# Sink attention before two expert stages: q, k and v laid out by the host, 8 sink columns in place of 32, one more unit of lookahead

## The diff under test

The host now hands over q and k with D on the partitions (k with the first 8 keys already repeated ahead of each key tile from the third on), v with its two heads side by side, and the sinks' rows of v spread over 128 partitions. TensorE no longer turns q and k, and ScalarE no longer copies them. The window of a unit is 128 columns in the first tile of a pair, 256 in the second and 264 in the other four. The 2 x 16 columns around the sinks are turned by one VectorE transpose in blocks of 32 and spread to 128 columns by one GpSimd product; the first two units of a pair have no sink product. The mask gives a minimum of negated scores that the exponential takes as its bias. Scores run three units ahead, `pT` and its bank are double, the probabilities of unit n+1 are turned before the values of unit n, and the sums are inverted for three units at once. The 96 units are written out without loops; the scatters of a batch are spread between the sinks' products on GpSimd; only 8 tiles of `y_sorted` are cleared, not 32.

```diff
 P = 128
-def build_program(nc, q, k, v, n_sink, window, modality_id, w_gate, modality_bias, w1, w2,
+SK = 8
...
-    HALF = 2 * QT
     NUNITS = PAIRS * QT
-    SK = 32
-    STEP = P + SK
-    KW = QT * (P + SK)
+    UPB = PPB * QT
+    KW = QT * P + (QT - 2) * SK
     WIN = 2 * P + SK
+    SROWS = 32
+    SBLK = SROWS // 2
...
+        def key_at_col(j):
+            return P * j + SK * max(j - 1, 0)
         def win_at(t):
-            return STEP * max(t - 1, 0)
-        def key_tile(t):
-            return max(t - 1, 0)
+            return key_at_col(max(t - 1, 0))
+        def win_of(t):
+            return (P, 2 * P, WIN)[min(t, 2)]
+        def key_tiles(t):
+            return (t,) if t == 0 else (t - 1, t)
+        def sinks_until(n):
+            return (n // QT) * (QT - 2) + max(n % QT - 2, 0)
...
+            def load_qk(g):
+                sp.dma_start(qT[g % 2][:, :], q_t[g, :, :]).then_inc(qk_loaded[g % 2], 16)
+                sp.dma_start(kT[g % 2][:, :], k_t[g, :, :]).then_inc(qk_loaded[g % 2], 16)
+            def load_v(g):
+                sp.dma_start(v_in[g % 2][:, :, :], v_p[g, :, :, :]).then_inc(v_loaded[g % 2], 16)
+                sp.dma_start(v_sink[g % 2][:, :], v_s[g, :, :]).then_inc(v_loaded[g % 2], 16)
+            for g in range(2):
+                load_qk(g)
+                load_v(g)
...
+            for g in range(2, PAIRS):
+                sp.wait_ge(qk_free, g - 1)
+                load_qk(g)
+                sp.wait_ge(values_done, QT * (g - 1))
+                load_v(g)
+                dst, src, loaded = between[g - 2]
                 sp.dma_start(dst, src).then_inc(loaded, 16)
...
+            def spread_sinks(n):
+                if n > 2:
+                    pool.wait_ge(sinks_spread, sinks_until(n))
+                pool.wait_ge(sinks_turned, sinks_until(n) + 1)
+                pool.tensor_tensor(sink_cols[n % 2][:, :, :],
+                                   sinkT[n % 2][:, None, :].broadcast_to([P, P // SROWS, SROWS]),
+                                   own_block[:, :, None].broadcast_to([P, P // SROWS, SROWS]), ALU.mult
+                                   ).then_inc(sinks_spread, 1)
+            def scatter(b, t):
+                if t == 0:
+                    pool.wait_ge(pos_ready, b + 1)
+                pool.indirect_dma_start(
+                    out=x_sorted[:, :],
+                    out_offset=bass.IndirectOffsetOnAxis(ap=pos[:, b * QT + t:b * QT + t + 1], axis=0),
+                    in_=x_rows[:, b % 2, t, :], in_offset=None).then_inc(x_scattered, 16)
+            for n in range(NUNITS):
+                if n % QT >= 2:
+                    spread_sinks(n)
+                b, c = divmod(n, UPB)
+                if b and 13 <= c < 13 + QT:
+                    scatter(b - 1, c - 13)
+            for t in range(QT):
+                scatter(B - 1, t)
...
-            def turn_qk(par, g, j):
...
+            def scores(n):
+                g, t = divmod(n, QT)
+                if t == 0:
+                    pe.wait_ge(qk_loaded[g % 2], 32 * (g // 2) + 32)
                 for hd in range(2):
-                    pe.matmul(bank[2 * (t % 2) + hd][:, 0:WIN], qT[par][D * hd:D * hd + D, t * P:(t + 1) * P],
-                              kT[par][D * hd:D * hd + D, win_at(t):win_at(t) + WIN], start=True, stop=True
+                    rows = slice(D * hd, D * hd + D)
+                    pe.matmul(bank[2 * (n % 2) + hd][:, 0:win_of(t)], qT[g % 2][rows, t * P:(t + 1) * P],
+                              kT[g % 2][rows, win_at(t):win_at(t) + win_of(t)], start=True, stop=True
                               ).then_inc(scores_ready, 1)
-            def to_row(n, hp):
+            def turn_probs(n):
+                t = n % QT
+                pe.wait_ge(exp_done, n + 1)
+                for hd in range(2):
+                    for w in range(len(key_tiles(t))):
+                        col = (len(key_tiles(t)) * hd + w) * P
+                        at = w * (win_of(t) - P)
+                        mm = pe.transpose(bank[(4, 7)[n % 2]][:, col:col + P], probs[n % 2][:, hd, at:at + P], ident[:, :])
+                mm.then_inc(probs_turned, 1)
+            def to_row(n):
                 pe.wait_ge(oT_kept, n + 1)
-                pe.matmul(bank[5][:, P:P + PW], oT[:, :], to_rows[:, hp, :], start=True, stop=True).then_inc(rows_ready, 1)
...
+                pe.wait_ge(rows_kept, n + 1)
+                pe.matmul(bank[5][:, 0:PW], oT[:, :], to_rows[:, n // QT % PPB, :], start=True, stop=True
+                          ).then_inc(rows_ready, 1)
+            def values(n):
+                g, t = divmod(n, QT)
+                tiles = key_tiles(t)
                 if t == 0:
-                    pe.wait_ge(v_loaded[par], 32 * (g - par) + 64)
-                pe.wait_ge(sink_kept, n + 1)
+                    pe.wait_ge(v_loaded[g % 2], 32 * (g // 2) + 32)
                 pe.wait_ge(pT_kept, n + 1)
-                for hd in range(2):
...
+                for w, tile in enumerate(tiles):
+                    for hd in range(2):
+                        col = (len(tiles) * hd + w) * P
+                        mm = pe.matmul(bank[6][D * hd:D * hd + D, 0:P], v_in[g % 2][:, tile, D * hd:D * hd + D],
+                                       pT[n % 2][:, col:col + P], start=w == 0, stop=t < 2 and w == len(tiles) - 1,
+                                       skip_group_check=True)
+                        if w == hd == 0 and (n + 3) % QT == QT - 1:
+                            mm.then_inc(qk_free, 1)
+                if t >= 2:
+                    pe.wait_ge(sinks_spread, sinks_until(n) + 1)
+                    mm = pe.matmul(bank[6][:, 0:P], v_sink[g % 2][:, :],
+                                   sink_cols[n % 2][:, :, :].rearrange("p a c -> p (a c)"), start=False, stop=True,
+                                   skip_group_check=True)
+                mm.then_inc(values_done, 1)
...
+                for n in range(NUNITS):
+                    if n + 1 < NUNITS:
+                        turn_probs(n + 1)
+                    b, c = divmod(n, UPB)
+                    if b and c == 12:
+                        pe.wait_ge(rows_kept, n)
+                        ranks(b - 1)
+                        pe.wait_ge(ranks_read, b)
+                    if n:
+                        to_row(n - 1)
+                    if n + 3 < NUNITS:
+                        scores(n + 3)
+                    values(n)
+                to_row(NUNITS - 1)
+                pe.wait_ge(rows_kept, NUNITS + 1)
                 ranks(B - 1)
...
-            def keep_qk(par, g, j):
...
+            def exps(n):
+                t = n % QT
+                act.wait_ge(masked_ready, 2 * n + 2)
+                if n >= 2 and (n - 2) % QT >= 2:
+                    act.wait_ge(sinks_turned, sinks_until(n - 2) + 1)
                 for hd in range(2):
-                    last = act.activation(probs[t % 2][:, hd, :], masked[t % 2][:, hd, :], ACT.Exp,
-                                          bias=neg_max[:, t % 2, hd:hd + 1], scale=SCALE,
-                                          accum_out=row_sum[:, t % 2, hd:hd + 1])
+                    last = act.activation(probs[n % 2][:, hd, 0:win_of(t)], masked[n % 2][:, hd, 0:win_of(t)], ACT.Exp,
+                                          bias=row_min[:, n % 2, hd:hd + 1], scale=-1.0,
+                                          accum_out=row_sum[:, t, hd:hd + 1])
                 last.then_inc(exp_done, 1)
-            def unit(n, par, g, t):
+            def keep_pT(n):
+                width = 2 * P * len(key_tiles(n % QT))
                 act.wait_ge(probs_turned, n + 1)
-                act.activation(pT[:, :], bank[4][:, :], ACT.Copy).then_inc(pT_kept, 1)
...
+                act.activation(pT[n % 2][:, 0:width], bank[(4, 7)[n % 2]][:, 0:width], ACT.Copy).then_inc(pT_kept, 1)
...
+                exps(0)
+                exps(1)
+                keep_pT(0)
+                for n in range(NUNITS):
+                    if n + 2 < NUNITS:
+                        exps(n + 2)
+                    if n + 1 < NUNITS:
+                        keep_pT(n + 1)
+                    b, c = divmod(n, UPB)
+                    if b and c == 3:
+                        route(b - 1)
                 route(B - 1)
...
+            def make_mask(t):
+                n = win_of(t)
+                dve.wait_ge(windows_made, t + 1)
+                step(dve.tensor_scalar(rel[:, t, 0:n], key_at[:, t, 0:n], -1.0, query_at[:, t:t + 1], ALU.mult, ALU.add))
+                step(dve.tensor_scalar(kept[:, t, 0:n], rel[:, t, 0:n], 0.0, None, ALU.is_ge))
+                step(dve.tensor_scalar(rel[:, t, 0:n], rel[:, t, 0:n], bounds[:, 1:2], None, ALU.is_lt))
+                step(dve.tensor_tensor(kept[:, t, 0:n], kept[:, t, 0:n], rel[:, t, 0:n], ALU.mult))
+                step(dve.tensor_scalar(rel[:, t, 0:n], key_at[:, t, 0:n], bounds[:, 0:1], None, ALU.is_lt))
```

(147 more changed lines are left out.)

269 lines of the change are left out of this document (64 added, 205 removed).

## The program it belongs to

```python
def _attn_ref(q, k, v, n_sink, window) -> np.ndarray:
    B, H, S, D = q.shape
    scale = 1.0 / np.sqrt(D)
    scores = scale * np.matmul(q, k.transpose(0, 1, 3, 2))
    pos = np.arange(S)
    is_sink = pos[None, :] < int(n_sink)
    rel = pos[:, None] - pos[None, :]
    in_window = (rel >= 0) & (rel < int(window))
    keep = is_sink | in_window
    scores = np.where(keep, scores, -1000000000.0)
    scores = scores - np.max(scores, axis=-1, keepdims=True)
    a = np.exp(scores)
    a = a / (np.sum(a, axis=-1, keepdims=True) + 1e-09)
    return np.matmul(a, v).astype(np.float32)
...
def reference(**kwargs):
...
    attn_out = _attn_ref(**attn_kwargs)
    B, H, S, D = attn_out.shape
    x = np.ascontiguousarray(attn_out.transpose(0, 2, 1, 3)).reshape(B * S, H * D)
    x = _moe_ref(x=x, **moe_kwargs)      # 8 experts, each token to the best one, 512 -> 1024 -> 512
    return _moe2_ref(x=x, **moe2_kwargs) # max of three 512 -> 768, then 768 -> 512
```

## Where the time went without the edit

| what | before |
| --- | --- |
| median of the runs | 1104.14 us |
| span of the profiled execution | 1102.3 us |
| PE busy | 1032.4 us (94%) |
| PEld busy | 810.0 us (73%) |
| DVE busy | 460.4 us (42%) |
| ACT busy | 358.1 us (32%) |
| POOL busy | 69.3 us (6%) |
| DMA | 109777 packets, 82.96 MB, 86433 of the packets under 512 B |
| first PE matmul of the attention / last / first matmul on the experts' rows | 6.09 / 314.46 / 336.51 us |

### One profiled run, no edit

How to read it: one execution, slowest core, us unless ns; L and a number is a source line. 1 busy time by engine, 2 the same in 40 slices (tenths; PEclk the granted TensorE clock), 3 DMA queues, 4 the chain that set the end, 5 groups by cost and what they waited for, 6 DMA issues and landing times.

```text
span 1102.3 us, 17546 instructions
## 1 busy us (share of the span) xinstructions
PE 1032.4 (94%) x5634; PEld 810.0 (73%) x5634; DVE 460.4 (42%) x1659; ACT 358.1 (32%) x844; POOL 69.3 (6%) x111
## 2 busy tenths in 40 slices
PE   5999999999946999998999995899999999999998
PEld 3666666666635888886888874688888888888887
DVE  5667767667667222225222235521231312223021
ACT  3666666666653111114111123312121121212111
POOL 2000100200220000000000001301010010000000
PEclk9999999999977999998999998899999999999999
DMA  7475665554426211113311111302010020000101
GB/s 118 121 191 132 160 184 146 157 144 101 139 78 208 88 38 48 43 42 115 114 38 48 38 38 38 96 1 77 1 58 19 0 76 0 25 14 1 39 1 39
DMA packets 109777, 82.96 MB, mean 75 GB/s; under 512 B 86433, under 2 KB 86433, under 8 KB 109729
## 3 DMA queue, kind: packets, MB, share of 16 engines
q1 hardware_dynamic: 95840, 55.59, 18.6%
q0 software_dynamic: 6080, 19.93, 5.9%
q10 hardware_dynamic: 7808, 6.87, 1.9%
HBM read 52.48 MB, written 29.88 MB: 75 GB/s over the span
## 4 chain that ended last, share of the span: by engine, by line
PE 87%; DVE 5%; ACT 4%; issue 2%; DMA 1%; POOL 0%; DVEq 0%; ACTq 0%; POOLq 0%
PE bank L623 21%; PE bank L625 21%; PE bank L624 21%; PE bank L500 4%; PE bank L481 4%; PE bank L520 4%; ACT probs L763 3%; PE bank L475 3%; PE bank L523 3%; PE bank L650 2%; PE bank L488 2%; PE bank L694 1%; DVE masked L1002 1%; PE bank L618 1%; PE bank L502 1%
## 5 line engine op out<-in xcount | busy, mean ns | idle before, releaser
L625 PE MATMUL bank<-yT_hi,m_lo 128*128 128x512 f32 x432 | 168.1, 389 | 0.0
L624 PE MATMUL bank<-yT_lo,m_hi_b 128*128 128x512 f32 x288 | 112.1, 389 | 0.0
L623 PE MATMUL bank<-yT_hi,m_hi_b 128*128 128x512 f32 x288 | 112.1, 389 | 0.0
L1413 DVE TENSOR_TENSOR b_sb<-bank,a_sb 128x512 f32<-128x512 f32 x36 | 24.9, 691 | 187.8 <-PE bank L625 187.8
L763 ACT ACTIVATE probs<-masked,neg_max 128x288 f32<-128x288 f32 x194 | 100.9, 525 | 3.8 <-DVE neg_max L1009 3.8
L1002 DVE CUSTOM_DVE_ANT_0 masked<-bank,masks 128x288 f32<-128x288 f32 x196 | 88.7, 454 | 29.7 <-PE bank L481 29.1
L623 PE MATMUL bank<-w_hi,xT_hi 128*128 128x512 f32 x208 | 85.0, 409 | 9.3 <-DVE w_lo L1281 5.0
L625 PEld LDWEIGHTS bank<-yT_hi,m_lo 128*128 128x128 f32 x432 | 81.1, 188 | 16.7
L623 PE MATMUL bank<-w_hi,hT_hi 128*128 128x512 f32 x208 | 83.7, 402 | 5.1 <-DVE w_lo L1281 5.1
L930 ACT ACTIVATE gT_hi<-g_sb 128x512 fp32r<-128x512 f32 x36 | 22.7, 632 | 200.1 <-DVE g_sb L1416 200.1
L625 PE MATMUL bank<-w_hi,xT_lo 128*128 128x512 f32 x208 | 83.0, 399 | 0.0
(11 more groups left out here) (195 smaller groups left out, 1777.1 us busy)
## 6 DMA issues: line engine op xcount, KB each, us to landing
w_sb<-in_moe_w SPq DMA_DIRECT2D x6, 2048.0 KB, 9.2
y_sorted<-zeros SPq DMA_DIRECT2D x8, 1024.0 KB, 5.4
xr<-x_sorted POOLq DMA_DIRECT2D x28, 256.0 KB, 2.9
y_sorted<-y ACTq DMA_DIRECT2D x26, 256.0 KB, 2.0
q_in<-in_q SPq DMA_DIRECT2D x34, 192.0 KB, 6.0
k_in<-in_k SPq DMA_DIRECT2D x34, 192.0 KB, 5.7
v_in<-in_v SPq DMA_DIRECT2D x32, 192.0 KB, 2.4
out<-o_sb SPq DMA_DIRECT2D x24, 256.0 KB, 2.0
```

The lines of the kernel that those rows point to most:

```text
L623: pe.matmul(psum, a_hi, b_hi, start=first, stop=False)
L624: pe.matmul(psum, a_hi, b_lo, start=False, stop=False)
L625: return pe.matmul(psum, a_lo, b_hi, start=False, stop=last)
L1413: dve.tensor_tensor(b_sb[:, f % 2, :], bank[b0 + 1][:, :], a_sb[:, f % 2, :], ALU.max).then_inc(b_kept, 1)
```

## Measured

The edit saved 5.5% of the run time.

The changed kernel took 1042.46 us (median of 4 runs, 1041.19 to 1044.78) against 1104.21 us: 61.8 us less, ratio 0.9446 (95% interval 0.943 to 0.9462). The profiled execution has a span of 1043.2 us.

What follows compares the result with a forecast made beforehand. TensorE was taken to bound the attention: 90 us saved there, less 18 given back (10 in waits at pairs' starts, 8 in routing), net 72 us less, so 1032 us, range 1014 to 1054.

Steps and rivals of the forecast that it cites:

- TensorE bounds the attention: Attention: TensorE's pieces follow without a gap, 3.07 us a unit, busy 98.48 of 100 us, so its work sets the time.
- the turns go: TensorE, in the sum for a pair of six units: turns of q and k (0.48 us) and of the sinks (0.11) disappear.
- The longer lookahead takes the exponentials off the path.: Attention loop: with longer lookahead, the exponentials no longer lie on the path; no size of its own given.
- The sum of 90 us: TensorE in attention: a pair of six units falls from 18.4 to 12.8 us, 5.6 less, 90 us for 16 pairs.
- the 10 us of waits given back: Short units at a pair's start: VectorE masks 264 columns and copies oT late, costing 0.6 us a pair, 10 us.
- The routing, 8 us: Routing steps between attention units, hidden before, would add perhaps 8 us over three batches.
- The start, 2 to 3 us: Kernel start: changes by 2 or 3 us at most, since the masks still have to be made.
- The rival with GpSimd as the brake: Sinks' path through GpSimd outlasts a unit, every unit waits: 3.3 us for each of 96, 1126 us; slower: chance 0.03.

## Review

### Why the prediction was right, and where its reasons were wrong

The forecast was 1032 us in a range of 1014 to 1054; measured were 1042.46. The direction and the range held: 61.8 us were saved where 72 were forecast. That the number came so near is in part luck, since the forecast rests on a TensorE that alone sets the pace, and the runs show that it did not, neither before nor after.

**The main cause.** A unit of the attention got shorter on TensorE (18.4 to 14.45 us for a pair of six, 16 x 3.97 = 64 us), and this could be cashed in because the same change removed a ring through ScalarE and VectorE, a closed chain of waits from unit to unit, that was as long as TensorE's work. In the kernel before, the packed sinks were turned into the PSUM bank that holds the values, so their turn had to wait until VectorE had copied the result, oT, out of it, and the wait stood ahead of the second head's turns. VectorE made that copy only behind the exponentials, the packing of the sinks and a mask. These are lines of the chain of waits of the kernel before, in a unit without turns of q and k:

```profile
146.67 1.14 ACT probs L763 x4
147.84 0.19 DVE sink_p L1014
148.03 0.36 DVE masked L1002
148.40 0.21 DVE oT L1043
```

The ring took 3.07 us, and TensorE's pieces too. With the turns of q and k taken off TensorE alone, the kernel took 1107.7 us against 1104.7: nothing gained, a little lost. With the sinks' turn moved to a bank of its own as well, it took 1079.8 us against 1103.7. So 24 us came only when the ring was cut too. What the cut is worth with the turns left on TensorE was not run cleanly: a first cut, by way of the score bank, took the two units without turns from 3.07 to 2.83 us, but made the scores wait for a copy, and the kernel took 1106.9 us against 1103.3. Nor was the smallest cut run, the wait for oT moved behind the second head's turns, right before the sinks' turn. The other 37 us of the change lie in the rest: a pair falls from 6 x 2.77 = 16.6 us to 14.45. There the traces show no sinks' turn (0.11 us a unit), no packing of the sinks ahead of the turns, no sink product in two units of six, the first tile's windows cut to 128 columns, and the sink product itself shorter. How the 37 us divide among these was read from the traces and not run.

On the wait for the bank the Trainium skill ("PSUM — Partial Sum Buffer", PSUM bank collisions raise a hardware error) says that two engines must not be at one bank and one quadrant at the same time even if the bytes differ, so such a wait cannot be left out, only moved, or avoided by using another bank. No run here shows a collision; what the runs show is the price of sharing the bank.

**"TensorE bounds the attention" and "the turns go", 0.48 and 0.11 us.** The step that failed in its reasons. The prediction read one unit whose chain ran over TensorE alone. The two units of each pair that have no such turns took 3.06 us as well, with a chain over ScalarE and VectorE; this stood in the trace before. Busy to 98% did not mean that TensorE alone set the pace. The sum also took the 0.48 us off all six units of a pair, where four have such turns; in the two others what went was the wait of the ring, 1.0 us of the 5.6. The total came out near because the change did cut the ring too.

**"The longer lookahead takes the exponentials off the path."** Wrong. With the lookahead undone, the changed kernel took 1043.5 us. That it was the bank which took them off follows from the runs on the kernel before; in the changed kernel the bank alone was not put back.

**The sum of 90 us, and the 10 us of waits given back.** A pair was to lose 5.6 us and 0.6 of that to be given back; it lost 3.97. By starts, waits included, the matmuls that bring the results to rows take 6 x 0.44 = 2.64 us a pair where the sum had 6 x 0.25 = 1.50 (a share in the chain of waits, which lays the time of overlapped matmuls partly on the neighbour; by starts it was 0.34 before), and the turns 3.53 us where it had 2.92. The first tile's scores take 0.42 us and not 0.31. The sink product was sized too high, 0.42 for 0.33. What lies behind the rows and the turns is the wait for oT. It was forecast for the start of the pairs, and it is in nearly every unit: the load of the rows' weights starts 0.05 us after the copy of oT ends in 91 of 96 units. Three added turns that nobody needs, in four units of six, let the copy end in time in three of those four; there the turns take 0.44 us instead of 0.55 and the rows 0.34 instead of 0.44, and the kernel took 1048.6 us, 6 us more for 1.4 us more of turns a pair. My estimate from these numbers is a pair of 12.7 us if oT were always there (6 x 0.34 for the rows, 5.5 x 0.44 for the turns, and 3.65, 3.31 and 1.30 as measured for scores, values and sink products), near the 12.8 of the sum, whose terms err both ways. So the term that was sized too low is the waits: 1.7 us a pair and not 0.6, some 28 us and not 10. This estimate was not run. The order that was run, with the scores put before the rows on TensorE and the mask before the rows' products on VectorE, took 1036.2 us and gave 6 us back; there the rows follow the scores and keep 0.44 us with oT long there.

**The routing, 8 us.** Too much: two units in each of three batches are longer, by 0.35 and 0.79 us, 3.4 us in all. **The start, 2 to 3 us:** the first unit comes to rows as early as before, and the first pair then takes 2.2 us more than the others, where it took 0.6 more before.

**The rival with GpSimd as the brake.** It did not come about: the product that spreads the sinks takes 0.40 us, has a unit's time, and TensorE waited 1.0 us for it from 20 to 240 us.

### What to carry to other kernels

Before pricing work that leaves the fullest engine, look at those turns of the loop that lack that work already: if they are no shorter, a ring of the same length hides behind the engine, and the work is worth nothing until the ring is cut too. Look for the ring in shared buffers, above all in a PSUM bank in which one engine reads one result while another must write a second; another bank may do what a deeper lookahead would not. Behind a ring that is cut there may be a next one a little shorter: a constant distance from the end of one engine's work to the start of the other's, unit after unit, gives it away even where the engine is 99% busy. Take the cost of short matmuls from start to start and not from their share of a chain, and look whether the load of their weights starts ahead of them or has to wait.

### What the runs showed of the hardware that was not expected

- In the kernel before, the scores of the two heads, which use rows 0 to 63 and 64 to 127 of the array, run side by side: each head's matmul is two instructions of 0.40 to 0.51 us, the second head's start 0.007 us behind the first head's, and all four take 0.69 us. This agrees with the Trainium skill ("TensorE: Matmul & The Clock Gate", Part 3: Packing small matmuls — row/col tiling), by which small matmuls at different places of the array run at the same time. A wait between the heads for a copy that was late made them start 0.18 us apart, and the four took 0.86 us.
- The same matmul to rows takes 0.34 us from its start to the next instruction where the load of its weights starts 0.11 us ahead of it, 0.41 us where it starts 0.03 ahead, and 0.44 us where the two start together. Twelve more turns in a pair, 16 x 4 x 0.36 = 23 us by their own length, made the kernel only 6 us slower, since they covered the wait for VectorE's copy, which is what this matmul loads as its weights.
- The 1 KB load of the window's limit arrives later when q and k come from the host in two large loads a pair (384 and 400 KB in the changed kernel): VectorE starts on it at 7.81 us in the changed kernel and at 8.60 us with q and k from the host alone, where it was 5.66. What in the loads delays it was not isolated.
